# Two query tiles' products with v in one run of 256 columns, in an attention and expert kernel

## What was changed

The products with v of two tiles (t even, and the one behind it) are issued together every second step: each block of v is loaded once and 256 columns of `probT` run through it. ACT copies both results with one instruction, and PE turns both back in the next even step, where DVE normalises both. Even and odd steps have an order of their own on PE and ACT: in even steps B's scores stand between the transposes of A and of B, in odd steps only point 0 does. On DVE, point 1 moves behind B's maximum. The factor of 1/8 goes into the operands of the scores, so the exponential's scale is 1 or 0, the maximum comes out negated, and scale and bias are each made from it without waiting for one another.

```diff
-APART = 2.0 ** 33
+APART = 2.0 ** 30
 SSCALE = 1.0 / D ** 0.5
...
-PE_STEP = ("output", "A scores", 0, "B scores", "A turn", 1, "values", 2, "B turn")
-ACT_STEP = (0, 1, "A turned", "A exp", "output", 2, "B exp", "B turned")
-DVE_STEP = ("output", 0, "A max", 1, "B max", 2)
+PE_STEP = (("output", "A scores", "A turn", "B scores", 1, 0, "B turn"),
+           ("A scores", "B scores", "values", "A turn", 0, 1, "B turn"))
+ACT_STEP = ((0, 1, "A turned", "A exp", 2, "B exp", "B turned"),
+            (0, 1, "A exp", "output", "A turned", 2, "B exp", "B turned"))
+DVE_STEP = ("output", 0, "A max", "B max", 1, 2)
...
-    def o_bank(last, t):
-        return ps_s[0] if last and t == T - 1 else ps_o
+    def o_cols(t):
+        return t % 2 * (P + 4 * E)
...
             def exp(n, t, hh):
-                act.wait_ge(soft_ready[hh], n * T + t + 1)
+                act.wait_ge(soft_ready[hh], 2 * (n * T + t + 1))
                 if not (isinstance(n, int) and T * n + t < 2):
                     act.wait_ge(p_turned[hh], n * T + t - 1)
                 i = 2 * (t % 2) + hh
                 act.activation(prob[:, hh, t % 2, :], ps_s[hh][:, 0:S], ACT.Exp, bias=nb[:, i:i + 1],
                                scale=sc[:, i:i + 1], accum_out=rs[:, hh, t:t + 1]).then_inc(exp_done[hh], 1)
-            def o_out(n, t, last):
-                act.wait_ge(pv_done, n * T + t + 1)
-                act.activation(oT[:, t % 2, :], o_bank(last, t)[:, 0:P], ACT.Copy).then_inc(o_copied, 1)
+            def o_out(n, t):
+                act.wait_ge(pv_done, n * T + t + 2)
+                act.activation(oT[:].rearrange("p t q -> p (t q)"), ps_o[:, 0:2 * P], ACT.Copy).then_inc(o_copied, 2)
...
                 w, hh, hf = PREP[i]
                 j = slice(hf * HALF, hf * HALF + HALF)
                 act.wait_ge(chunk_turned, i + 1)
-                act.activation((qs if w == "q" else kh)[:, 0, hh, j], prep_bank(0, i)[:, 0:HALF], ACT.Copy).then_inc(hi_done, 1)
+                act.activation((qs if w == "q" else kh)[:, 0, hh, j], prep_bank(0, i)[:, 0:HALF], ACT.Copy,
+                               scale=share_of(w)).then_inc(hi_done, 1)
             def round_tile(n, mpar, r):
                 w, hh = TILES[r]
                 act.wait_ge(tile_turned, n * NTILES + r + 1)
-                act.activation((qs if w == "q" else kh)[:, mpar, hh, :], tile_t[:], ACT.Copy).then_inc(tile_hi, 1)
+                act.activation((qs if w == "q" else kh)[:, mpar, hh, :], tile_t[:], ACT.Copy, scale=share_of(w)).then_inc(tile_hi, 1)
...
-                        elif what == "output" and not (first and t < 2):
-                            m, _, u = back(n, par, t - 2)
-                            o_out(m, u, False)
+                        elif what == "output" and not (first and t < 3):
+                            m, _, u = back(n, par, t - 3)
+                            o_out(m, u)
                 if last:
                     soft(2)
                     turned_out(n, par, T - 1, 1, ps_s[1])
-                    o_out(n, T - 2, last)
-                    o_out(n, T - 1, last)
+                    o_out(n, T - 2)
                     soft(3)
 
+            act.wait_ge(share_qk_set, 4)
...
-            def pv(n, half, par, t, very_first, last):
+            def pv(n, half, par, t):
+
                 if t == 0:
                     pe.wait_ge(v_loaded[par], half * 32 + 32)
                 for hh in range(2):
-                    pe.wait_ge(pt_ready[hh], n * T + t + 1)
-                to = o_bank(last, t)
-                if not very_first and to is ps_o:
+                    pe.wait_ge(pt_ready[hh], n * T + t + 2)
+                if not (isinstance(n, int) and n * T + t == 0):
                     pe.wait_ge(x_done, n * T + t)
                 for u in range(T):
                     for hh in range(2):
-                        mm = pe.matmul(to[64 * hh:64 * hh + 64, 0:P], v_in[:, par, hh, u * D:(u + 1) * D],
-                                       probT[:, hh, t % 2, u * P:(u + 1) * P], start=(u == 0), stop=(u == T - 1))
-                mm.then_inc(pv_done, 1)
-
-            def turn_o(n, t, last):
-                pe.wait_ge(o_copied, n * T + t + 1)
+                        mm = pe.matmul(ps_o[64 * hh:64 * hh + 64, 0:2 * P], v_in[:, par, hh, u * D:(u + 1) * D],
+                                       probT[:, hh, :, u * P:(u + 1) * P], start=(u == 0), stop=(u == T - 1))
+                mm.then_inc(pv_done, 2)
+
+            def turn_o(n, t):
+                pe.wait_ge(o_copied, n * T + t - t % 2 + 2)
                 if isinstance(n, int) and n == 0:
                     pe.wait_ge(turn_w_ready, 4)
                 if isinstance(n, int):
                     w = turn_w[:, n % DC, :]
                 else:
                     w = turn_w[:, bass.ds(n % DC, 1), :].rearrange("p a d -> p (a d)")
-                pe.matmul(o_bank(last, t)[:, P:2 * P + 4 * E], oT[:, t % 2, :], w, start=True, stop=True).then_inc(o_turned, 1)
+                pe.matmul(ps_o[:, o_cols(t):o_cols(t) + P + 4 * E], oT[:, t % 2, :], w, start=True, stop=True).then_inc(o_turned, 1)
...
-                    m2, p2, u2 = back(n, par, t - 2)
-                    m3, _, u3 = back(n, par, t - 3)
-                    h2 = half if t >= 2 else half - (1 - par)
                     turn1 = not (first and t < 1)
-                    for what in PE_STEP:
+                    for what in PE_STEP[t % 2]:
                         if what == "A scores":
                             scores(n, par, t, 0, first)
                         elif what == "B scores":
...
                             turn_p(m1, p1, u1, 0, first and t == 1)
                         elif what == "B turn" and turn1:
                             turn_p(m1, p1, u1, 1, False)
-                        elif what == "values" and not (first and t < 2):
-                            pv(m2, h2, p2, u2, first and t == 2, False)
-                        elif what == "output" and not (first and t < 3):
-                            turn_o(m3, u3, False)
+                        elif what == "values" and not (first and t < 3):
+                            m3, p3, u3 = back(n, par, t - 3)
+                            pv(m3, half if t >= 3 else half - (1 - par), p3, u3)
+                        elif what == "output" and not (first and t < 4):
+                            m4, _, u4 = back(n, par, t - 4)
+                            turn_o(m4, u4)
+                            turn_o(m4, u4 + 1)
                         elif isinstance(what, int):
                             point(n, half, par, t, what, last)
                 if last:
-                    turn_o(n, T - 3, last)
+                    turn_o(n, T - 4)
+                    turn_o(n, T - 3)
                     turn_p(n, par, T - 1, 0, False)
                     turn_p(n, par, T - 1, 1, False, ps_s[1])
-                    pv(n, half, par, T - 2, False, last)
-                    pv(n, half, par, T - 1, False, last)
-                    turn_o(n, T - 2, last)
+                    pv(n, half, par, T - 2)
                     ranks(2)
-                    turn_o(n, T - 1, last)
+                    turn_o(n, T - 2)
+                    turn_o(n, T - 1)
...
+            for rows, of_q, of_k in ((slice(0, 64), SSCALE, 1.0), (slice(64, 128), 1.0, SSCALE)):
+                dve.memset(share_qk[rows, 0:1], of_q).then_inc(share_qk_set, 1)
+                dve.memset(share_qk[rows, 1:2], of_k).then_inc(share_qk_set, 1)
...
                 dve.wait_ge(proj_loaded, 16)
-                dve.tensor_copy(pj[:, 0, cols], pjf[:]).then_inc(pj_ready, 1)
+                dve.wait_ge(share_qk_set, 4)
+                dve.tensor_scalar(pj[:, 0, cols], pjf[:], share_of("k"), None, ALU.mult).then_inc(pj_ready, 1)
                 dve.tensor_copy(pj[0:64, 2:4, both].rearrange("p m (b n) -> p m b n", b=2),
                                 pjf[0:64, :].rearrange("p (m b n) -> p m b n", m=1, b=1).to_broadcast([64, 2, 2, NB])).then_inc(pj_ready, 1)
                 dve.wait_ge(pj_ready, 1)
-                dve.tensor_tensor(pj[:, 1, cols], pjf[:], pj[:, 0, cols].bitcast(F), ALU.subtract).then_inc(pj_ready, 1)
+                dve.scalar_tensor_tensor(out=pj[:, 1, cols], in0=pjf[:], scalar=share_of("k"), in1=pj[:, 0, cols].bitcast(F),
+                                         op0=ALU.mult, op1=ALU.subtract).then_inc(pj_ready, 1)
                 dve.wait_ge(pj_ready, 3)
-                dve.tensor_copy(pj[64:128, 2, both].rearrange("p (b n) -> p b n", b=2),
-                                pj[64:128, 1, cols].bitcast(F).rearrange("p (b n) -> p b n", b=1).to_broadcast([64, 2, NB])).then_inc(pj_ready, 1)
+                dve.tensor_scalar(pj[64:128, 2, both].rearrange("p (b n) -> p b n", b=2),
+                                  pj[64:128, 1, cols].bitcast(F).rearrange("p (b n) -> p b n", b=1).to_broadcast([64, 2, NB]),
+                                  1.0 / SSCALE ** 2, None, ALU.mult).then_inc(pj_ready, 1)
...
```

(41 more changed lines are left out.)

## The program it belongs to

```python
def _attn_ref(q, k, v, proj):              # q, k, v: 2 x 8 heads x 768 x 64
    scale = 1.0 / np.sqrt(D)
    q_bits = (np.einsum('bhsd,dk->bhsk', q, proj) > 0).astype(np.int64)
    k_bits = (np.einsum('bhsd,dk->bhsk', k, proj) > 0).astype(np.int64)
    ...
    mask = q_bucket[:, :, :, None] == k_bucket[:, :, None, :]
    scores = scale * np.matmul(q, k.transpose(0, 1, 3, 2))
    scores = np.where(mask, scores, -1000000000.0)
    scores = scores - np.max(scores, axis=-1, keepdims=True)
    attn = np.exp(scores)
    attn = attn / (np.sum(attn, axis=-1, keepdims=True) + 1e-09)
    return np.matmul(attn, v)

x = attn_out.transpose(0, 2, 1, 3).reshape(1536, 512)
x = _moe_ref(x, ...)     # gate, best 2 of 8 experts, 512 -> 1024 -> 512, relu
x = _moe2_ref(x, ...)    # 512 -> 2048, a rational function, -> 512
```

## The kernel as it stood

| what | before |
| --- | --- |
| time, median of 3 | 940.24 us (940.02 to 943.18) |
| the profiled execution | 941.44 us, its span 939.8 us |
| PE busy | 918.5 us (98% of the span) |
| DVE, ACT, POOL busy | 580.6, 494.8, 453.6 us |
| PE busy from 60 to 290 us | 226.12 of 230 us, granted clock 1.00 |
| one scale, one bias (L1478, L1481) | mean 154 and 214 ns |
| four products for the bits of one tile (L1068) | next PE work 0.70 us after their first, from 158.48 to 159.19 us |

### One profiled run, no edit

One profiled execution on the slowest core, in us unless ns is written; L12 is line 12 of the kernel. 1 busy time (PEld: TensorE's weight loads), 2 busy tenths in 40 slices (PEclk: granted clock), 3 DMA queues, 4 the chain that ended last, 5 costly groups with the idle time before them and its releaser, 6 DMA issues.

```text
span 939.8 us, 18020 instructions
## 1 busy us (share of the span) xinstructions
PE 918.5 (98%) x5592; PEld 795.1 (85%) x5593; DVE 580.6 (62%) x1295; ACT 494.8 (53%) x890; POOL 453.6 (48%) x365
## 2 busy tenths in 40 slices
PE   6999999999999999999999999999899999999998
PEld 4888888888867888888888888888899898999897
DVE  7888898899786222222222222222988878778776
ACT  4787778777742222222222222222677777777875
POOL 5733353335454656626544446504776553553221
PEclk9899999999999999999999999999999999999999
DMA  7884454533349798867968587816620110210000
GB/s 176 210 243 136 105 149 133 142 102 95 115 161 294 239 299 259 256 203 239 307 206 264 180 263 250 257 66 189 204 67 24 57 45 1 67 33 1 33 1 35
DMA packets 85206, 143.52 MB, mean 153 GB/s; under 512 B 12578, under 2 KB 44578, under 8 KB 84642
## 3 DMA queue, kind: packets, MB, share of 16 engines
q1 hardware_dynamic: 44240, 72.45, 26.1%
q0 software_dynamic: 19328, 54.53, 18.2%
q10 hardware_dynamic: 21586, 15.87, 6.2%
HBM read 122.90 MB, written 19.92 MB: 152 GB/s over the span
## 4 chain that ended last, share of the span: by engine, by line
PE 90%; DVE 6%; ACT 2%; issue 1%; DMA 0%; ACTq 0%; POOLq 0%; DVEq 0%
PE ps_o L1275 17%; PE ps_s L1249 17%; PE ps_s L1345 13%; PE ps_t L1101 7%; PE ps_t L1330 6%; PE ps_o L1114 6%; PE ps_s L1330 3%; PE ps_m L1330 3%; PE ps_s L1092 3%; PE ps_s L1093 3%; PE ps_s L1260 3%; PE ps_m L1068 2%; PE ps_o L1126 1%; DVE mx L1476 1%; PE ps_s L1275 1%
## 5 line engine op out<-in xcount | busy, mean ns | idle before, releaser
L618 POOL TENSOR_TENSOR w_r<-raw,w_r 128x1024 f32 (+1 forms) x72 | 172.0, 2401 | 110.9 <-DMA raw<-in_moe_w 52.1
L1249 PE MATMUL ps_s<-w_r,xT 128*128 (+1 forms) x744 | 177.1, 394 | 0.1
L1275 PE MATMUL ps_o<-w_r,hT 128*128 x720 | 168.7, 390 | 0.8 <-DVE hT L1732 0.8
L1249 PEld LDWEIGHTS ps_s<-w_r,xT 128*128 128x128 f32 x744 | 137.4, 188 | 28.2 <-issue 0.8
L1275 PEld LDWEIGHTS ps_o<-w_r,hT 128*128 128x128 f32 x720 | 134.9, 188 | 29.1 <-issue 1.2
L1345 PE MATMUL ps_s<-w_r,g_r 128*128 128x512 f32 x549 | 138.3, 396 | 2.2 <-DVE g_r L1825 2.2
L1738 DVE COPY y_sb<-ps_o 128x512 f32<-128x512 f32 x30 | 20.7, 691 | 187.0 <-PE ps_o L1275 187.0
L1345 PEld LDWEIGHTS ps_s<-w_r,g_r 128*128 128x128 f32 x549 | 102.1, 189 | 21.3 <-issue 2.5
L779 POOL TENSOR_TENSOR m<-q,g_r 128x384 f32<-128x384 f32 x64 | 65.6, 1024 | 112.7 <-DVE g_r L1813 112.5
L931 ACT ACTIVATE hT<-ps_s 128x1024 fp32r<-128x1024 f32 x30 | 30.8, 1027 | 154.0 <-PE ps_s L1260 149.1
L841 ACT ACTIVATE probT<-ps_t 128x768 f32<-128x768 f32 x93 | 75.8, 815 | 49.8 <-PE ps_t L1101 49.8
(11 more groups left out here) (278 smaller groups left out, 1542.6 us busy)
## 6 DMA issues: line engine op xcount, KB each, us to landing
w_r<-in_moe_w POOLq DMA_DIRECT2D x32, 1024.0 KB, 8.5
raw<-in_moe_w SPq DMA_DIRECT2D x56, 512.0 KB, 3.7
q_in<-in_q SPq DMA_DIRECT2D x56, 176.0 KB, 3.5
k_in<-in_k SPq DMA_DIRECT2D x56, 176.0 KB, 3.6
y_slots<-y_sb ACTq DMA_DIRECT2D x31, 256.0 KB, 4.1
xg<-x_slots ACTq DMA_DIRECT2D x118, 64.0 KB, 3.6
raw<-in_moe_w SPq DMA_DIRECT2D x16, 256.0 KB, 3.3
raw<-in_moe_w_in SPq DMA_DIRECT2D x8, 512.0 KB, 4.9
```

The source lines that it names most:

```text
L618: pool.tensor_tensor(of_chunk(buf, 1, n), raw[:, par, :], of_chunk(buf, 0, n).bitcast(F), ALU.subtract).then_inc(split_done, 1)
L1249: mm = pe.matmul(ps_s[0][:, o * 512:o * 512 + 512], xT[:, par, part, c * P:c * P + P], w_r[:, buf, wpart, col:col + 512], start=(c == 0 an ...
L1275: mm = pe.matmul(y_bank(i), hT_of(i)[:, half, c * P:c * P + P], w_r[:, buf, whalf, col:col + DM], start=(c == 0 and half == 0 and whalf == 0),
```

## Timing with the edit

The edit cost 3.3% of the run time.

| what | before | after |
| --- | --- | --- |
| time, median | 941.17 us (940.02 to 943.18) | 972.95 us (972.26 to 973.73) |
| ratio to before, 95% interval | 1 | 1.0332 (1.0318 to 1.0346) |
| the profiled execution | 941.44 us, its span 939.8 us | 972.99 us, its span 970.9 us |
| PE, PEld busy | 98%, 85% | 95%, 79% |
| two steps with bits in both | 10.69 us (129.79 to 140.48) | 11.76 us (137.55 to 149.31) |

The last two rows are distances between starts of products with v at the same step. The kernel became slower by 31.8 us, outside the range given. The difference arises in the attention: about 4 us for each of its pairs of heads (4.1 in the one measured here). At the first expert product behind the attention the changed kernel is 29.6 us late (312.47 us against 282.88), of the 31.1 us by which the spans of the profiled executions differ.

What follows compares the result with a forecast made beforehand. PE was taken to bound the attention. Waits less the saving gave 16 + 5 us (seven pairs of heads, and the last without bits), the end about 1.5 us; two thirds of this gave 955 us, range 936 to 970 us.

Steps and rivals of the forecast that it cites:

- PE sets the time, and each new wait of it counts: Attention: PE works without gaps at full clock, so its saved work counts, and so does every new wait.
- B's transpose waits for the copy of A: Odd steps, transposes sharing one buffer: PE waits 0.2 us with bits, 0.9 us in step 1 with nothing to cover.
- The next scores wait for the exponential: From even to odd step, B's scores to its next scores: PE waits 0.4 us with bits, about 1.1 without.
- The sum of the waits: Attention, two steps: new waits add 0.7 us with bits and 2.0 us without, before the 0.35 us saving.
- The cut to two thirds: Whole sum for the attention: some waits should turn out shorter than summed, so two thirds is taken, giving 955 us.
- The saving of 0.35 us for two steps, 8 us in all: Products with v: 24 wide records take 2.75 us against 2.92, and one 0.17 us gap goes; 24 pairs of steps.
- The end of the attention, 1.5 us more: End of the attention: the last products, now together behind the last copy, add about 1.5 us.
- The independent scale and bias are off the path before: Scale and bias before the exponential: the shorter way to the bias is off the old kernel's path; no saving counted.
- The other side, 934 us with waits that nearly vanish: Attention: shortened chain and idle ACT deliver in time, saving stays, 934 us; faster by over 0.5% had chance 0.15.

## Review

### Why the prediction was right in direction and wrong in size

The kernel became slower because the pairing takes the products with v away from between the transposes of A and B. They hid ACT's copy there in every step. The paired products read both slots of `probT`, so the copy of the next tile can't be written before them, and the products have to stand ahead of A's transpose. PE then waited 17.3 us for the copy (1.0 before), and 12.7 us for the exponential (1.6 before), since two scores of the same head now follow closely from every even to every odd step. That is 27.4 us of new waiting in 31.8 us of time. The old kernel with nothing changed but the place of the products took 988.43 us against 941.74, so the place alone is enough.

I had forecast 955 us, and it took 972.95. Three steps failed: a cut of the waits by a third (8 us), a saving counted twice too large (4 us), and a price of each wait beyond its length that was left out (an estimated 5 to 7 us, which makes 32 to 34 us with the waits, where I had summed 29.8).

**PE sets the time, and each new wait of it counts.** Right. In the old kernel, with only the place of the products changed, PE waited 46.4 us in the row for the copy where it had waited 1.0, and the kernel took 46.7 us more (988.43 against 941.74). With ACT's copy of the changed kernel halved it took 964.09 us, with the maximum halved 959.79, and with both 951.88 us: the two gains add up.

**B's transpose waits for the copy of A: 0.9 us in an odd step without bits, 0.2 with.** Right: 0.99 and 0.30 us in the trace.

**The next scores wait for the exponential, 0.4 us with bits and 1.1 without.** Right. With bits the trace has 0.33 us for B, in some steps with 0.16 for A ahead of it. Without bits, B's next scores begin 2.57 us after the last ones end, with 1.5 us of PE's own work between: 1.07 us are lost, as forecast, but in three pieces. These are 0.30 us for the copy of A in the even step, which I had put at nothing, 0.21 us for A's exponential and 0.26 for B's, and a restart behind each.

**The sum of the waits.** I had 0.7 us for two steps with bits (the two terms, 0.2 and 0.4, add to 0.6) and 2.0 without. For a pair of heads with bits that is 3.4 us (twice 0.7 and once 2.0), and 29.8 us over all, where the trace has 27.4 more than before. Right.

**The cut to two thirds.** This is the first step that failed. Waits, saving and end together gave 22.5 us more, or 963 us; I took two thirds because "some of these waits should turn out shorter than summed", and no row said so. It took nearly 8 us off. The waits were nearly as long as summed.

**The saving of 0.35 us for two steps, 8 us in all.** This is the term that was mis-sized. I had expected 24 records of double width to take 2.75 us instead of twice 1.46, and a gap of 0.17 us to go on top. The long records take 2.74 us. But the 1.46 us hold the gap already: the weight loads take 1.29 us of them, and 0.17 us pass idle ahead of B's transpose. So it was counted twice. Nor does the width help: with the long run broken up into 48 records of 128 columns in one row these take 2.78 us, and the kernel took 972.19 us, the same. What was truly saved is 0.18 us for two steps, 4 us in all. No other saving shows: two steps with bits grew by 1.07 us, and hold 0.79 us of waiting (0.30, 0.16 and 0.33). The Trainium skill, on the page "Perfetto Trace Analysis" under "Matmuls", says that larger matmuls are more efficient than smaller ones, when possible; here the trace hardly bears that out from 128 to 256 columns.

**The price of a wait beyond its length.** This was left out, and it is an estimate. With only the place of the products changed, a wait of 0.99 us at the matmul lengthened the step by 1.15 us (6.48 against 5.33; without bits 5.77 against 4.65), where the weight load was idle for 1.20 us; over the whole attention it was 0.11 us beyond the waiting for each step. In the changed kernel two steps with bits grew by 1.07 us; with the 0.18 saved and less the 0.79 of waiting that leaves 0.46 us for three waits, 0.15 each. Over the whole of it the waits (27.4), the end (1.3) and the 4 us saved make 24 to 25 us, where the attention grew by 29.6 and the kernel by 31.8. The 5 to 7 us that are left are 0.08 to 0.11 us for each of the 33 and 34 waits. So the size is between 0.08 and 0.16 us, and no run changed the restart alone.

**The end of the attention, 1.5 us more, since the last products now stand together behind the last copy.** Right: from the last transpose of B to the first expert product it was 14.4 us before and 15.7 after.

**The independent scale and bias are off the path before.** Right: alone they gave 940.86 us against 941.64. In the changed kernel they are on it: made dependent again they cost 6 us (978.96 us).

**The other side, 934 us with waits that nearly vanish.** Nothing of this came. Its premise, that the idle ACT brings the copies just in time, fails on ACT's position: it can't start its copy before the transpose has ended, however idle it is. The same page of the Trainium skill, under "Matmuls", advises independent groups to rotate through PSUM banks so that one is emptied while the next is computed. This case agrees in the reverse: the two transposes share one buffer, and only other work in between hid that. A second buffer for the transposes was not tried: the kernel already allocates eight banks of 512 columns for its five PSUM tensors.

### What to carry to other kernels

When a change moves work on an engine that is never idle, list for each moved piece which latency it covered where it stood, and which two uses of one buffer it held apart; price these first, and more than by the bare length of the wait. Then check the gain itself alone: here 24 wide matmuls and 48 of half the width in one row took nearly the same time (2.74 and 2.78 us). See too that a distance between two starts doesn't already hold the gap that is to be saved. And when waits are summed from rows, don't discount the sum without a row that shows slack.

### What the runs showed of the hardware that was not expected

- Double width gained nothing for fp32 products of 64 weight columns issued for two heads alternately: 57.9 ns a record at 128 columns (2.78 us by 48), 114 ns at 256 (2.74 us by 24).
- A stretch of 24 such records costs 1.46 us alone, but 1.39 us as half of a row of 48, where the idle 0.17 us of the weight load behind it stands once instead of twice.
- The start of the attention differs between executions by the granted clock. From 20 us to the first products with v it was 0.56 in the profiled run of the kernel before, a mix of the levels of 1.2 and 2.4 GHz, and the products began at 31.64 us; in that with only the scale and bias part it was 1.00 and they began at 28.05 us. In the 10 us ahead of 20 us PE was busy for 7.88 and 7.36 us, at a granted clock of 1.00 in both. The spans, 939.8 and 938.5 us, differ by less than the start, so most of those 3.6 us was made up later.
